# A fused FFT and two MLP layers on one core: row buffers and load order of the prefix, a squared gate, and the split of the first tile's sum one slot later

## The chip, the cores and the metric

The kernel runs on one core of a Trainium2 chip. TensorE multiplies matrices (here PE, with weight loads as PEld), VectorE (DVE), ScalarE (ACT) and GpSimd (POOL) work elementwise, and SyncE's queue (SP) issues all transfers. The metric is the device time of one execution in microseconds, the median of three runs.

## What is computed

`x` is (2, 3008, 256) in fp32. The reference takes the real part of a two-dimensional FFT over sequence and columns, and sends its 6016 rows through two MLPs of width 2048:

```python
X = np.fft.fft(np.fft.fft(x, axis=1), axis=2).real       # attention stand-in
h = X @ w_in1                                            # 256 -> 2048
g = np.where(h >= 1, h, np.where(h <= -1, 0.0, (h + 1) ** 2 / 4))
y = g @ w_out1                                           # 2048 -> 256
h2 = y @ w_in2
g2 = np.maximum(0.01 * h2, h2)
out = g2 @ w_out2
```

## The kernel before

**Numbers.** Each fp32 product is made of three matmuls on a high and a low part (`_hi`, `_lo`, type fp32r): hi x hi, hi x lo, lo x hi. The high part is a rounded copy made by ScalarE; the low part is the difference, made by VectorE (for the second layer's activation by GpSimd, `split_g2`, line 426). The column FFT is folded into the first weight matrix (`fold_w`, `fold_out`), in four quarters; one row of that product, the "alternating sums", leaves through `m_row` (line 688) to DRAM (`store_m`) and comes back spread over the partitions as `w1m` (`load_m`).

**Stages.** The sequence FFT is a first stage of 16 chunks (`stage1`, eight before the slots and eight inside the first ones), which goes through a DRAM scratch (`store_stage1`, `load_z`), and a second stage for each tile (`stage2`, with `fold_z` and `edge` ahead of it). There are 12 tiles of up to 512 columns, and each has 16 blocks of 128 hidden units: 192 units, one a slot.

**Slots.** Every engine runs the same loop over slots `g`, each with its own list of work in a fixed order, and they meet in semaphores. On TensorE a slot of the steady loop is `hidden2` (h2 of unit g-19), `sum1` (adds unit g-3 to the first layer's output in two PSUM banks), `sum2` (adds unit g-20 to the second's), at some slots `stage2` for the next tile, and `hidden1` (h of unit g). In slots 0 to 19 (up to `LAG_A2`), the prologue, the order is `hidden2`, `hidden1`, a `stage1` of the second batch in odd slots from 3 to 17, a `fold_w` in slots 1, 2, 4 and 6, `sum1` and `stage2`. In the prologue units alternate between the banks `p_eo` and `p_h2`; from slot 19 on there is only `p_eo`, so `hidden1(g)` waits until VectorE has read unit g-1 (`h1_done`, line 617).

**VectorE and ScalarE.** In VectorE's slot `g`, unit g-1 becomes `e_full` (line 893) and the two halves of `h` (lines 914, 916). Unit g-2 passes the gate: ScalarE computes a = relu(h/2 + 1/2) (`upper`, line 737), VectorE h = max(h, a) (line 898) and then min(a, 1) * h (line 925). Unit g-3 is split (`split_g1`, lines 729 and 865). For the second layer ScalarE makes 0.01 * h2 (line 746), VectorE the max (line 871) and ScalarE the high part (line 753). At slots 16, 32, ... the next tile's input is split (`split_x1`); at slots 18, 34, ... the finished sum of a tile is split into `y1_hi` and `y1_lo` (lines 779, 932), which `hidden2` of the next slot needs. Weights of the first output matrix are split in slots of `WO_SLOT`, those of the second layer in slots of `W2_SLOT`; the first quarter of `wo` is split ahead of slot 0.

**SP.** One queue carries every transfer in the order of the code, and a wait in it holds all behind it. `m_row` is one row: the copy of quarter t waits until the store of quarter t-1 has landed (line 687).

Of the kernel before, what the change touches and what calls it, by code (L numbers as in the profile page):

```python
# [40 lines left out]
def fft_mlp_mlp(nc, x, w_in1, w_out1, w_in2, w_out2, f47, twid, coltf, out):  # L41
# [5 lines left out]
    with ctx:  # L47
# [611 lines left out]
        def _(act):  # L659
# [94 lines left out]

            def slot(g, j):
# [8 lines left out]
                if g % FB == 4 and g >= LAG_B2 + FB:
# [4 lines left out]
                    nc.scalar.copy(y_out[:, 0:2, :].rearrange("p r d -> p (r d)"), p_y2[0][:]).then_inc(y2_act, 1)  # L769
                if 0 <= n2 < UNITS:  # L770
                    leaky(n2, j)
                if g % FB == 2 and FB < g < UNITS + FB:
                    tile = g // FB - 1
                    act.wait_ge(b1_done, FB * (tile + 1 + j))
                    if tile > 0:
                        act.wait_ge(a2_done, FB * (tile + j))
                    for d in range(2):
                        w = cols2(tile * FB)
                        nc.scalar.copy(y1_hi[:, d, 0:w], p_y1[d][:, 0:w]).then_inc(y1_hi_done, 1)  # L779
# [26 lines left out]
        def _(dve):  # L806
# [191 lines left out]
```

## Time and profile before

| | |
|---|---|
| runs (3) | 1025.94 us median, 1024.07 to 1027.97 |
| profiled execution | 1026.06 us |
| its span | 1024.2 us |
| TensorE busy | 1005.7 us (98%) |
| VectorE busy | 780.0 us (76%) |
| ScalarE busy | 512.8 us (50%) |
| mean granted TensorE clock | 0.991 |

The span runs from the first to the last instruction; the time of the execution is 1.9 us longer. Busy times are unions of instruction times on an engine. Matmul ends are modelled, so that where TensorE runs without a break its rows overlap, and it is the starts that tell the time of a piece of work. The granted clock is a share of 2.4 GHz; 0.50 is 1.2 GHz.

### The profile page before, as it was taken

How to read it: one execution, taken by the hardware profiler on the slowest of the kernel's cores; microseconds unless marked ns; L12 is line 12 of the kernel's file. 1: busy time of each engine (PE TensorE's matmuls, PEld its weight loads, DVE VectorE, ACT ScalarE, POOL GpSimd, SP SyncE). 2: the span in 40 equal slices, each digit the busy share in tenths (PEclk: the TensorE clock that was granted, in tenths of full speed). 3: DMA queues.
4: the chain of work that ended last, by engine and by line, in shares of the span. 5: the costliest groups of instructions: out<-in, count | busy, mean ns of one | idle time of the engine just before them, and what ended most of it. 6: DMA issues, size and time to landing. Idle time of an engine off the chain costs nothing.

```text
span 1024.2 us, 17766 instructions
## 1 busy us (share of the span) xinstructions
PE 1005.7 (98%) x6018; PEld 883.7 (86%) x6018; DVE 780.0 (76%) x1503; ACT 512.8 (50%) x920; POOL 232.4 (23%) x184
## 2 busy tenths in 40 slices
PE   9799899999999999999999999999999999999997
PEld 4576788888888888888889889889888888889997
DVE  1699788877877877877887787787787787786654
ACT  4355555544544544544554554454554454454443
POOL 1000122222222222222222222222222222223210
PEclk9899999999999999999999999999999999999999
DMA  8872310100100100010010010010010010010000
GB/s 212 283 213 72 90 61 6 52 2 5 53 1 0 26 31 0 5 51 0 5 51 0 5 52 0 5 51 0 5 51 0 5 51 0 0 26 1 2 21 16
DMA packets 25243, 38.62 MB, mean 38 GB/s; under 512 B 3471, under 2 KB 16666, under 8 KB 25214
## 3 DMA queue, kind: packets, MB, share of 16 engines
q1 hardware_dynamic: 25214, 38.25, 13.2%
q8 instruction: 16, 0.26, 0.1%
q14 instruction: 13, 0.11, 0.0%
HBM read 25.76 MB, written 12.47 MB: 37 GB/s over the span
## 4 chain that ended last, share of the span: by engine, by line
PE 96%; DVE 1%; DMA 1%; ACT 0%; SPq 0%; issue 0%; DVEq 0%
PE p_h L448 25%; PE p_y2a L448 14%; PE p_y2b L448 14%; PE p_eo L448 14%; PE p_y1a L448 13%; PE p_y1b L448 13%; PE p_so L448 2%; PE p_se L448 1%; DMA alternating_sums<-m_row 0%; DMA x_raw<-x 0%; DVE h L898 0%; DVE g_lo L865 0%; DMA stage_scratch<-wraw 0%; DVE e_full L893 0%; DVE y_lo L932 0%
## 5 line engine op out<-in xcount | busy, mean ns | idle before, releaser
L426 POOL TENSOR_TENSOR g_lo<-g,g_hi 128x512 fp32r<-128x512 f32 x176 | 228.6, 1299 | 751.3 <-DVE g_lo L865 749.3
L746 ACT ACTIVATE g<-p_h 128x512 f32<-128x512 f32 (+1 forms) x184 | 109.1, 593 | 257.8 <-PE p_h L448 257.8
L893 DVE SCALAR_TENSOR_TENSOR e_full<-xm,w1m,p_eo 128x256 f32<-128x256 f32 x183 | 87.9, 480 | 176.5 <-PE p_eo L448 176.4
L753 ACT CAST g_hi<-g 128x512 fp32r<-128x512 f32 (+1 forms) x192 | 117.7, 613 | 182.0 <-DVE g L871 182.0
L925 DVE SCALAR_TENSOR_TENSOR h<-a,h 128x512 f32<-128x512 f32 (+1 forms) x192 | 158.4, 825 | 0.0
L737 ACT ACTIVATE a<-h,half 128x512 f32<-128x512 f32 (+1 forms) x192 | 137.0, 713 | 16.5 <-DVE h L916 16.4
L448 PE MATMUL p_h<-y_hi,wi_hi 128*128 128x512 f32 (+1 forms) x368 | 144.3, 392 | 0.8 <-ACT y_hi L779 0.8
L448 PE MATMUL p_h<-y_hi,wi_lo 128*128 128x512 f32 (+1 forms) x368 | 144.0, 391 | 0.0
L448 PE MATMUL p_h<-y_lo,wi_hi 128*128 128x512 f32 (+1 forms) x368 | 142.3, 392 | 0.0
L871 DVE TENSOR_TENSOR g<-p_h,g 128x512 f32<-128x512 f32 (+1 forms) x184 | 125.4, 681 | 8.8 <-ACT g L746 7.9
L898 DVE TENSOR_TENSOR h<-h,a 128x512 f32<-128x512 f32 (+1 forms) x192 | 130.0, 677 | 1.1 <-ACT a L737 1.1
L865 DVE TENSOR_TENSOR g_lo<-h,g_hi 128x512 fp32r<-128x512 f32 (+1 forms) x192 | 130.1, 677 | 0.6 <-ACT g_hi L729 0.6
L729 ACT CAST g_hi<-h 128x512 fp32r<-128x512 f32 (+1 forms) x192 | 114.5, 596 | 0.0
L448 PE MATMUL p_y2a<-wo_hi,g_hi 128*128 128x256 f32 x384 | 99.0, 280 | 0.7 <-ACT g_hi L753 0.7
L448 PE MATMUL p_y2a<-wo_lo,g_hi 128*128 128x256 f32 x384 | 99.7, 281 | 0.0
L448 PE MATMUL p_y2b<-wo_hi,g_hi 128*128 128x256 f32 x368 | 96.1, 282 | 0.0
L448 PE MATMUL p_y2b<-wo_lo,g_hi 128*128 128x256 f32 x368 | 95.8, 282 | 0.0
L448 PEld LDWEIGHTS p_h<-y_hi,wi_lo 128*128 128x128 f32 x368 | 69.2, 188 | 14.8
L448 PE MATMUL p_y1a<-g_hi,wo_hi 128*128 128x512 f32 (+1 forms) x192 | 79.8, 415 | 0.0
L448 PEld LDWEIGHTS p_y2a<-wo_hi,g_hi 128*128 128x128 f32 x384 | 72.3, 188 | 8.0 <-ACT g_hi L753 0.9
L448 PEld LDWEIGHTS p_y2a<-wo_lo,g_hi 128*128 128x128 f32 x384 | 72.2, 188 | 6.6
L448 PE MATMUL p_y2a<-wo_hi,g_lo 128*128 128x256 f32 x384 | 77.5, 283 | 0.0
(126 smaller groups left out, 2127.9 us busy)
## 6 DMA issues: line engine op xcount, KB each, us to landing
z<-stage_scratch SPq DMA_DIRECT2D x24, 256.0 KB, 3.2
out<-y_out SPq DMA_DIRECT2D x46, 128.0 KB, 2.3
x_raw<-x SPq DMA_DIRECT2D x16, 256.0 KB, 6.4
tw<-twid SPq DMA_DIRECT2D x24, 128.0 KB, 3.0
stage_scratch<-s SPq DMA_DIRECT2D x8, 384.0 KB, 3.1
wi_raw<-w_in SPq DMA_DIRECT2D x4, 512.0 KB, 6.9
wo_raw<-w_out SPq DMA_DIRECT2D x4, 512.0 KB, 8.9
wraw<-w_in SPq DMA_DIRECT2D x4, 512.0 KB, 4.8
```

The lines of the kernel that those rows point to most:

```text
L426: nc.gpsimd.tensor_tensor(g2_lo[l2 % 2][:, 0:w], g2[l2 % 2][:, 0:w], f32(g2_hi[l2 % 2][:, 0:w]), ALU.subtract).then_inc(g2_lo_done, 1)
L448: return nc.tensor.matmul(ps, lhsT, rhs, start=start, stop=stop, skip_group_check=skip)
L729: nc.scalar.copy(g1_hi[l % 2][:, 0:w], h1[l % 4][:, 0:w]).then_inc(g1_hi_done, 1)
L737: nc.scalar.activation(a1[m % 2][:, 0:w], h1[m % 4][:, 0:w], ACT.Relu, bias=half[:], scale=0.5).then_inc(a1_done, 1)
L746: nc.scalar.mul(g2[n2 % 2][:, 0:w], h2_bank(n2)[:, 0:w], 0.01).then_inc(leak_done, 1)
L753: nc.scalar.copy(g2_hi[n2 % 2][:, 0:w], g2[n2 % 2][:, 0:w]).then_inc(g2_hi_done, 1)
L865: nc.vector.tensor_tensor(g1_lo[l % 2][:, 0:w], h1[l % 4][:, 0:w], f32(g1_hi[l % 2][:, 0:w]), ALU.subtract).then_inc(g1_lo_done, 1)
L871: nc.vector.tensor_tensor(g2[n2 % 2][:, 0:w], h2_bank(n2)[:, 0:w], g2[n2 % 2][:, 0:w], ALU.max).then_inc(g2_done, 1)
L893: nc.vector.scalar_tensor_tensor(e_full[n % 2][:], xm[:], w1m[:, f:f + 1], eo_bank(n)[:, 0:PAIRS], ALU.mult, ALU.add).then_inc(e_done, 1)
L898: nc.vector.tensor_tensor(h1[m % 4][:, 0:w], h1[m % 4][:, 0:w], a1[m % 2][:, 0:w], ALU.max).then_inc(top_done, 1)
L925: nc.vector.scalar_tensor_tensor(h1[m % 4][:, 0:w], a1[m % 2][:, 0:w], 1.0, h1[m % 4][:, 0:w], ALU.min, ALU.mult).then_inc(g1_done, 1)
```

## The change

`m_row` gets two rows with a semaphore each. `store_m(0)` goes ahead of the stage-1 stores, `load_wi(3)` ahead of `load_m(1)`, and the loads of x chunks 12 to 15 and of `wo` quarters 2 and 3 move into SP's slots 6 to 9. The first `wo` quarter is split in slot 1. The gate becomes max(h, min(a^2, 1)): ScalarE squares `a` in place (`square`), and VectorE's first max is gone. In VectorE's slots up to 19, `halves` stands ahead of the splits. The split of tile 0's sum moves from slot 18 to slot 19 on both engines, and there the second layer's first max comes after the gate.

```diff
-WO_SLOT = {5: 1, 9: 2, 13: 3}
+WO_SLOT = {1: 0, 5: 1, 9: 2, 13: 3}
...
             def store_m(t):
                 sp.wait_ge(m_done, t + 1)
-                sp.dma_start(m_dram[:, t * 512:(t + 1) * 512], m_row[:]).then_inc(m_out, 16)
+                sp.dma_start(m_dram[:, t * 512:(t + 1) * 512], m_row[:, t % 2, :]).then_inc(m_out[t % 2], 16)
...
-            for c in range(2):
-                store_stage1(c)
             store_m(0)
+            store_stage1(0)
             load_wi(2)
+            store_stage1(1)
             load_m(0)
             load_wo(0)
             store_m(1)
             store_stage1(2)
+            load_wi(3)
             load_m(1)
-            load_wi(3)
...
-            load_wo(2)
-            for c in range(NCH + 4, 2 * NCH):
-                load_x(c)
-                if c == NCH + 5:
-                    load_wo(3)
... (SP's slot, ahead of load_w2)
+                if 6 <= g < 10:
+                    load_x(NCH + g - 2)
+                if g in (6, 8):
+                    load_wo(g // 2 - 1)
... (ScalarE)
-                    if t > 0:
-                        act.wait_ge(m_out, 16 * t)
-                    nc.scalar.copy(m_row[:], p_fold[t == 1][1][0:1, :]).then_inc(m_done, 1)
+                    if t > 1:
+                        act.wait_ge(m_out[t % 2], 16 * (t // 2))
+                    nc.scalar.copy(m_row[:, t % 2, :], p_fold[t == 1][1][0:1, :]).then_inc(m_done, 1)
...
+            def square(m, j):
+                w = cols2(m)
+                act.wait_ge(q1_done, m + 1 + FB * j)
+                nc.scalar.activation(a1[m % 2][:, 0:w], a1[m % 2][:, 0:w], ACT.Square).then_inc(a1_done, 1)
...
                 if 0 <= l < UNITS:
                     split_g1(l, j)
+                if 0 <= m < UNITS:
+                    square(m, j)
...
+                if g == LAG_A2:
+                    split_y1(0, j)
                 if 0 <= n2 < UNITS:
                     leaky(n2, j)
-                if g % FB == 2 and FB < g < UNITS + FB:
...
+                if g % FB == 2 and LAG_A2 < g < UNITS + FB:
+                    split_y1(g // FB - 1, j)
... (VectorE)
-                if 0 <= m < UNITS:
-                    dve.wait_ge(a1_done, m + 1 + FB * j)
-                    w = cols2(m)
-                    nc.vector.tensor_tensor(h1[m % 4][:, 0:w], h1[m % 4][:, 0:w], a1[m % 2][:, 0:w],
-                                            ALU.max).then_inc(top_done, 1)
+                if 0 <= n < UNITS and g <= LAG_A2:
+                    halves(n, j)
                 if 0 <= l < UNITS:
                     split_g1(l, j)
...
+                if 0 <= n < UNITS and g > LAG_A2:
+                    halves(n, j)
+                if g == LAG_A2:
+                    split_y1(0, j)
+                if 0 < n2 < UNITS:
                     maximum(n2, j)
...
                 if 0 <= m < UNITS:
-                    dve.wait_ge(top_done, m + 1 + FB * j)
+                    dve.wait_ge(a1_done, m + 1 + FB * j)
                     w = cols2(m)
                     nc.vector.scalar_tensor_tensor(h1[m % 4][:, 0:w], a1[m % 2][:, 0:w], 1.0, h1[m % 4][:, 0:w],
-                                                   ALU.min, ALU.mult).then_inc(g1_done, 1)
+                                                   ALU.min, ALU.max).then_inc(g1_done, 1)
+                if n2 == 0:
+                    maximum(n2, j)
```

`halves` holds the two instructions of lines 914 and 916 as they were, and `split_y1` those of lines 779 and 932 with their waits.

## Rows read from the trace of the kernel before

**Rows 1.** The page, the chain that ended last, by engine.
```profile
PE 96%; DVE 1%; DMA 1%; ACT 0%; SPq 0%; issue 0%; DVEq 0%
```
**Rows 2.** Busy time by stretch: PE, PEld, DVE, ACT, POOL, clock, DMA, GB/s.
```profile
80.00:90.00 10.00, 9.88 (x45) 6.61 (x43) 10.00 (x21) 7.10 (x12) 0.00 (x0) 1.00 0.26 79
400.00:800.00 400.00, 400.00 (x2469) 358.34 (x2468) 316.89 (x604) 199.70 (x359) 103.93 (x80) 1.00 0.07 18
```
**Rows 3.** The same by half microseconds, where the clock changes.
```profile
32.50:33.00 0.50, 0.47 (x4) 0.50 (x5) 0.50 (x2) 0.00 (x0) 0.00 (x0) 0.89 0.49 139
43.00:43.50 0.50, 0.50 (x2) 0.19 (x1) 0.50 (x2) 0.00 (x0) 0.00 (x0) 0.87 0.99 393
...
94.00:94.50 0.50, 0.50 (x5) 0.50 (x5) 0.50 (x3) 0.06 (x1) 0.00 (x0) 0.83 1.12 195
...
107.50:108.00 0.50, 0.00 (x0) 0.00 (x0) 0.50 (x2) 0.00 (x0) 0.00 (x0) 0.98 0.59 176
111.00:111.50 0.50, 0.50 (x3) 0.40 (x2) 0.50 (x3) 0.50 (x1) 0.00 (x0) 0.60 0.00 0
```
**Rows 4.** Timeline, prefix: start, us, engine, line, instruction [idle before <-releaser].
```profile
27.70 0.69 ACT L685 ACTIVATE w1o_hi<-p_h,c_raw 128x512 fp32r<-128x512 f32 x1 [1.13 <-PE p_h L448]
30.33 0.57 ACT L688 COPY m_row<-p_h 1x512 f32<-1x512 f32 x1 [1.94 <-DMA alternating_sums<-m_row]
31.01 0.75 DVE L828 SCALAR_TENSOR_TENSOR w1o_lo<-p_h,c_raw,w1o_hi 128x512 fp32r<-128x512 f32 x1 [3.72 <-ACT m_row L688]
32.53 0.76 PE L448 MATMUL p_se<-tw,zf 128*128 128x64 f32 x4 [4.86 <-DVE zf L818]
```
**Rows 5.** Landing of tile 0's z; the slowest kind of load.
```profile
DMA to landing us min/median/max: 2.6/3.1/3.5
...
wo_raw<-w_out SPq DMA_DIRECT2D x4, 512.0 KB, 8.9
```
**Rows 6.** Timeline, TensorE: first matmul of slots 13 to 18, then slots 19 to 21.
```profile
81.10 0.28 PE L448 MATMUL p_h<-xe_hi,w1e_hi 128*128 128x256 f32 x1
...
84.90 0.28 PE L448 MATMUL p_eo<-xe_hi,w1e_hi 128*128 128x256 f32 x1
...
87.48 0.39 PE L448 MATMUL p_h<-xe_hi,w1e_hi 128*128 128x256 f32 x1
...
92.23 0.36 PE L448 MATMUL p_eo<-xe_hi,w1e_hi 128*128 128x256 f32 x1 [0.67 <-ACT xo_hi L712]
...
96.95 0.41 PE L448 MATMUL p_h<-xe_hi,w1e_hi 128*128 128x256 f32 x1
...
101.11 0.28 PE L448 MATMUL p_eo<-xe_hi,w1e_hi 128*128 128x256 f32 x1
...
104.13 0.47 PE L448 MATMUL p_h<-y_hi,wi_hi 128*128 128x512 f32 x1 [0.77 <-ACT y_hi L779]
...
108.22 0.58 PE L448 MATMUL p_eo<-xe_hi,w1e_hi 128*128 128x256 f32 x1 [2.35 <-DVE h L916]
...
111.85 0.40 PE L448 MATMUL p_h<-y_hi,wi_hi 128*128 128x512 f32 x1
...
116.77 0.40 PE L448 MATMUL p_h<-y_hi,wi_hi 128*128 128x512 f32 x1
```
**Rows 7.** Timeline, VectorE in slot 12.
```profile
78.60 0.70 DVE L898 TENSOR_TENSOR h<-h,a 128x512 f32<-128x512 f32 x1
79.20 0.70 DVE L865 TENSOR_TENSOR g_lo<-h,g_hi 128x512 fp32r<-128x512 f32 x1
```
**Rows 8.** Timeline, ScalarE: the table, a slot's Relu and Cast, a weight split.
```profile
0.75 1.28 ACT L677 ACT_TABLE_LOAD   x1 [0.75 <-PEq L989]
...
97.90 0.72 ACT L737 ACTIVATE a<-h,half 128x512 f32<-128x512 f32 x1 [1.28 <-DVE h L916]
98.53 0.60 ACT L729 CAST g_hi<-h 128x512 fp32r<-128x512 f32 x1
...
109.32 1.04 ACT L719 CAST wi_hi<-wraw 128x1024 fp32r<-128x1024 f32 x1
```

More of the change, by code:

```diff
@@ L82, in fft_mlp_mlp @@
         early = ExitStack()
-        c_raw, f_raw, m_row = sb("c_raw", [P, 2, CW], F32), sb("f_raw", [P, P], F32), sb("m_row", [1, 512], F32)
+        c_raw, f_raw, m_row = sb("c_raw", [P, 2, CW], F32), sb("f_raw", [P, P], F32), sb("m_row", [1, 2, 512], F32)
         x_raw = [sb(f"x_raw{i}", [P, CH, D], F32, early) for i in range(6)]
@@ L116, in fft_mlp_mlp @@
         fold_done, fold_hi, fold_lo = sem("fold_done"), sem("fold_hi"), sem("fold_lo")
-        m_done, m_out, m_in = sem("m_done"), sem("m_out"), [sem(f"m_in{t}") for t in range(QUARTERS)]
+        m_done, m_out, m_in = sem("m_done"), [sem("m_out0"), sem("m_out1")], [sem(f"m_in{t}") for t in range(QUARTERS)]
         z_in, t_in = [sem("z_in0"), sem("z_in1")], [sem("t_in0"), sem("t_in1")]
@@ L753, in split_g2, with split_y1 @@
                 nc.scalar.copy(g2_hi[n2 % 2][:, 0:w], g2[n2 % 2][:, 0:w]).then_inc(g2_hi_done, 1)
+            def split_y1(tile, j):
+                act.wait_ge(b1_done, FB * (tile + 1 + j))
+                if tile > 0:
+                    act.wait_ge(a2_done, FB * (tile + j))
+                for d in range(2):
+                    w = cols2(tile * FB)
+                    nc.scalar.copy(y1_hi[:, d, 0:w], p_y1[d][:, 0:w]).then_inc(y1_hi_done, 1)
             def slot(g, j):
@@ L769, in slot @@
                     nc.scalar.copy(y_out[:, 0:2, :].rearrange("p r d -> p (r d)"), p_y2[0][:]).then_inc(y2_act, 1)
+                if g == LAG_A2:
+                    split_y1(0, j)
                 if 0 <= n2 < UNITS:
                     leaky(n2, j)
-                if g % FB == 2 and FB < g < UNITS + FB:
[L773 to L779, printed above, removed]
+                if g % FB == 2 and LAG_A2 < g < UNITS + FB:
+                    split_y1(g // FB - 1, j)
                 if g % FB == 12 and g < UNITS - FB:
@@ L872, in maximum, with halves @@
                                         ALU.max).then_inc(g2_done, 1)
+            def halves(n, j):
+                h, e, p0 = h1[n % 4], e_full[n % 2], ROWS - cols2(n)
+                dve.wait_ge(e_done, n + 1 + FB * j)
+                nc.vector.tensor_tensor(h[:, 0:PAIRS], e[:], eo_bank(n)[:, PAIRS:ROWS], ALU.add)
+                nc.vector.tensor_tensor(h[:, ROWS - 1 - p0:PAIRS - 1:-1], e[:, p0:PAIRS],
+                                        eo_bank(n)[:, PAIRS + p0:ROWS], ALU.subtract).then_inc(h1_done, 1)
             def split_g2(n2):
@@ L881, in split_g2, with split_y1 @@
                                         ALU.subtract).then_inc(g2_lo_done, 1)
+            def split_y1(tile, j):
+                for d in range(2):
+                    dve.wait_ge(y1_hi_done, 2 * (tile + j) + d + 1)
+                    w = cols2(tile * FB)
+                    nc.vector.tensor_tensor(y1_lo[:, d, 0:w], p_y1[d][:, 0:w], f32(y1_hi[:, d, 0:w]),
+                                            ALU.subtract).then_inc(y1_lo_done, 1)
             def slot(g, j):
                 n, m, l, n2 = g - 1, g - 2, g - LAG_B1, g - LAG_A2
-                h, f = h1[n % 4], n % FB
+                f = n % FB
                 if 0 <= n < UNITS:
@@ L922, in slot @@
                 if 0 <= m < UNITS:
-                    dve.wait_ge(top_done, m + 1 + FB * j)
+                    dve.wait_ge(a1_done, m + 1 + FB * j)
                     w = cols2(m)
                     nc.vector.scalar_tensor_tensor(h1[m % 4][:, 0:w], a1[m % 2][:, 0:w], 1.0, h1[m % 4][:, 0:w],
-                                                   ALU.min, ALU.mult).then_inc(g1_done, 1)
-                if g % FB == 2 and FB < g < UNITS + FB:
-                    tile = g // FB - 1
-                    for d in range(2):
-                        dve.wait_ge(y1_hi_done, 2 * (tile + j) + d + 1)
-                        w = cols2(tile * FB)
-                        nc.vector.tensor_tensor(y1_lo[:, d, 0:w], p_y1[d][:, 0:w], f32(y1_hi[:, d, 0:w]),
-                                                ALU.subtract).then_inc(y1_lo_done, 1)
+                                                   ALU.min, ALU.max).then_inc(g1_done, 1)
+                if n2 == 0:
+                    maximum(n2, j)
+                if g % FB == 2 and LAG_A2 < g < UNITS + FB:
+                    split_y1(g // FB - 1, j)
                 if half_tile(g, 7, 10) is not None:
```

15 lines of the change are left out of this document (3 added, 12 removed).

## The prediction

> **What bounds the kernel now.** I read the page first, then the busy times by stretch, then the timeline of the first 120 us. The chain that ended last is TensorE for 96% of the span, and from 400 to 800 us TensorE is busy in all of it, while VectorE works 317 us of 400 and ScalarE 200 [rows 1, 2]. So once the loop runs, the change can move instructions between ScalarE and VectorE and win nothing; it can only lose, if one of them became longer than TensorE's slot. What can be won lies before 117 us. There VectorE is full (10.00 of 10 us between 80 and 90, ScalarE 7.10, and TensorE has begun to lose time, 9.88) [rows 2]. One more thing is to be seen in the same view: the granted clock falls from 2.4 to 1.2 GHz (0.50) after each long wait of TensorE, at about 33, 94 and 108 us, and each time the matmuls behind it take up to double time [rows 3].
>
> **The measure of a slot.** A slot of the loop is 116.77 - 111.85 = 4.92 us [rows 6]. It holds 12 matmuls of 512 columns and 18 of 256, 10,752 columns, so 0.457 ns a column. `hidden1` (6 x 256) is 0.70 us, `sum1` (6 x 512) 1.40 us, so an even slot of the prologue (units 12 and later, no fold) needs 2.10 us of TensorE. An odd one, with a stage-1 product, took 84.90 - 81.10 = 3.80 us without a wait [rows 6]. Against these I read the starts of `hidden1`, one a slot (slot 13 is 81.10, slot 14 84.90, and so on) [rows 6]:
> - slot 14: 87.48 - 84.90 = 2.58, lost 0.48; slot 15 by the same measure should end at 91.28 and ended near 91.40: 0.6 lost together.
> - slot 16: its matmuls should start at 91.40 and `hidden1` starts at 92.23 and then waits for the low half of the split too; slot 17 starts at 96.95. 5.55 us for 2.10, lost 3.45, some 1.3 of it by the half clock from 94 us [rows 3].
> - slot 17: 101.11 - 96.95 = 4.16, lost 0.36 (still half clock at its start).
> - slot 18: `sum1` ends at 101.11 + 2.10 = 103.21; `hidden2(0)` starts at 104.13, after ScalarE's split of tile 0's sum.
> - `hidden2(0)` takes 1.4 us, to about 105.6, and `hidden1(19)` starts at 108.22: 2.6 us, of which the row puts 2.35 down to `h`, VectorE line 916. VectorE had stood behind the split of the sum and only then ran slot 19.
> - 111.85 - 108.22 = 3.63 us for 2.10: 1.53 lost to half clock between 108 and 111.3 [rows 3, 6].
>
> **The change, part by part.**
> *Row buffers.* The second copy into `m_row` waits on ScalarE until the first row's store has landed: ScalarE is done with `w1o_hi` at 27.70 + 0.60 = 28.30 and starts the copy at 30.33; VectorE's `w1o_lo` waits 3.72 us for it, `zf` follows, and TensorE starts stage 2 at 32.53 after 4.86 us of nothing [rows 4]. With a row of its own the copy starts at 28.30: 2.03 us earlier. What is late next? `z`: issued from 23.8, landed 2.6 to 3.5 us after issue, so by 27.8 [rows 5], half a microsecond before ScalarE and 1.8 before VectorE (`w1o_lo` then 28.98, `zf` 29.65). So all of the 2.03 us reaches TensorE: stage 2 starts at 30.5. Term: -2.0.
> *Load order.* The row's store goes ahead of two stores of stage 1, `wi(3)` ahead of the second row's load, and four x loads and two wo loads move from ahead of the slots into slots 6 to 9. SP carries all of it; what is behind it are store and load of the rows and the z and tw loads of tile 1, which get earlier. The moved loads are issued near 54 (x 12, wo 2) and 60 to 65 us (x 14, wo 3, x 15) by SP's waits in those slots, and are wanted at about 73, 66, 86, 80 and 90 us. The slowest kind of load takes 8.9 us [rows 5]. Hidden under at least 2 us of slack everywhere; term 0, and 0 to +1 as bounds.
> *Squared gate.* `max` (128x512) leaves VectorE: 79.20 - 78.60 = 0.60 us of its time a slot [rows 7]. ScalarE gets a `Square` of 128x512. Nothing in the trace is a Square; the nearest are Relu, same shape, SBUF to SBUF, 0.72 us with 0.63 to the next start, and Cast with 0.60 [rows 8]. I take 0.62 of ScalarE's time; bounds 0.5 and 0.72. In the loop VectorE goes from 79% to 67% and ScalarE from 50% to 62% of a slot, both beside TensorE: 0. The new chain gate, cast, square, gate is 0.70 + 0.52 + 0.72, about 2.0 us with the hand-overs, against a slot of 2.10 to 3.80 in pairs of 5.90 us. In the prologue VectorE's slot is 0.6 us shorter, so it stops lagging: slot 14 and 15 give back 0.6. ScalarE now has the fuller queue: 2 x (0.63 + 0.52 + 0.62) + 1.0 for two stage-1 copies (96x512, by the Cast row) + 1.0 for a weight split [rows 8] = 5.5 of 5.90.
> *Slot 16.* Without the lag of VectorE, ScalarE can take up unit 14 at 86.4 (times shifted by the 2.0, TensorE's slot 16 is then due at 88.8), casts, squares and finishes `xo_hi` at 88.8; VectorE finishes `xo_lo` near 89.65 where TensorE wants it at 89.1 (its own slot-16 work queued in the order of the code, each at the durations of [rows 7, 8]). So 0.6 us stay lost in place of 3.45: -2.85. No wait this short was followed by half clock, so slot 17 gives its 0.36 too.
> *Split of the sum one slot later.* The last `sum1` of tile 0 still ends before the split can start: the 0.9 us before `hidden2(0)` and its 1.4 stay. But `halves(18)` now stands ahead of the split on VectorE, so `hidden1(19)` follows `hidden2(0)` at once: -2.6. With the wait goes the half clock behind it: -1.5.
> *First max behind the gate.* Its price shows one slot on. `hidden2(0)` has drained 0.3 us after `hidden1(19)` starts; with 0.6 for ScalarE's 0.01 multiple and 0.7 for the max, `maximum(0)` ends at 1.6. Then come on ScalarE the cast of g2 (0.5), the weight split of slot 19 (1.04, 0.95 to the next [rows 8]), Relu (0.63) and `g1_hi(17)` (0.6): 4.4 us after `hidden1(19)`. `sum1(17)` wants it 2.10 + 1.40 = 3.5 us after. Term +0.85, bounds 0 and +1.5.
> Sum: -2.03 - 0.60 - 2.85 - 0.36 - 2.60 - 1.53 + 0.85 = -9.1 us.
> *Clock at the start.* The wait ahead of stage 2 shrinks by 2.0, from 4.86 to about 2.9 us. The wait at 105.6 of 2.6 us was followed by half clock, so I expect it here too; but the low stretch that now begins just as stage 2 does (32.9 to 43.2) [rows 3] may begin somewhat later. Bounds: 0, and 4.6 us if it does not come at all (2.6 of the 5.2 us of stage 2, and 2.0 of what lies from 38.5 to 43.2). I take 0.5.
> The profiled execution took 1026.06 us (1024.2 of span, 1.9 around it), the median of the runs 1025.94; 1026.06 - 9.1 - 0.5 = 1016.5.
>
> **The rivals.**
> *The clock stays up.* If 2.9 us of waiting are not enough, or the fall comes only when stage 2 is mostly done, 2 to 4.6 us more are won: 1012 to 1015, say 1013.5. For it: the 0.93 us at 103.2 had no fall behind it, and the fall at 33 came 5.4 us after TensorE's last matmul. Against: 2.6 us sufficed at 108, and two shorter waits of together 2 us at 94.
> *ScalarE takes VectorE's place in the prologue.* 5.5 of 5.90 us leaves 0.4 a pair, and slots 15 to 19 add the x split (0.65), copies and weight splits. With a Square at 0.72 and each hand-over a tenth longer, ScalarE is 0.3 late a pair over four pairs; x1 then arrives 1 to 2 us late and the half clock returns behind it. It gives back 1.2 + 1.5 + 1.3 = 4: 1020.5.
> *The change does not shorten the path.* VectorE's lag was harmless before slot 14 (TensorE ran 3.80 us slots), and if the waits at 91 and 105 us simply move to `y_hi` and `g_hi`, only the 2.0 of the row buffer and 1 to 2 of the rest remain: 1022.5.
> *Slower: Square needs another table.* ScalarE loads its table once, in 1.28 us, for Copy and Relu [rows 8]. Were Square in a different set, each slot would load twice: 0.63 + 3 x 0.52 + 0.62 + 2 x 1.28 = 5.4 us a slot against 4.92, +0.5 over 176 slots, and +2.3 over 17 prologue slots: 1026 - 9 + 88 + 39 = 1144. With one load a slot (4.1 us) the loop would still hide it; it decides from the second. The Trainium skill (ScalarE: Activation LUTs, "Table sets: the hidden batching unit") names relu, copy, identity and abs as functions that every set carries, and Square is not in that list. It also prices a switch at about 2.66 us with its drain ("What ACT_TABLE_LOAD costs"), by which, as an estimate, a slot would be 8.1 us and the kernel near 1640; the trace agrees with the 1283 ns of the load itself, and no run here shows the drain. Against the rival: Square is a cheap function of the kind that has shared one load here so far.
>
> **How the numbers follow.** Forecast (fall of the clock at or shortly after the start of stage 2, sum as above) 0.50; clock stays up 0.22; ScalarE binds the prologue 0.16; path not shortened 0.08; table 0.04. Forecast and clock rival together reach down to 1012.5, the ScalarE rival up to 1020.8; what lies outside is the table, most of the unshortened path and the far end of the clock: range 1012.5 to 1020.8. Around the likeliest alone it would be 1015 to 1018.2. 0.5% is 5.1 us, about what a measurement tells from no change: faster by more than that is all below 1020.8, 0.50 + 0.22 + 0.13 = 0.85; the same 0.11; slower 0.04.
>
> **What would show it.** The copy into `m_row` from `p_h` at 28.3 with no idle time before it, and stage 2 at 30.5. `hidden1(16)` at 88.8 with a wait under 1 us. `hidden1(19)` within 0.3 us of the end of `hidden2(0)`. `sum1(17)` waiting 0.5 to 1 us for ScalarE's `g_hi`. No half clock at 94 and 108. Slots of 4.92 us afterwards. VectorE's busy time down by 192 x 0.70 = 134 us or a little less, ScalarE's up by 110 to 140. A second table load, ScalarE over 9 tenths anywhere, or a loop slot above 4.92 would prove me wrong; so would a TensorE that waits for `x_raw` or `wo_raw`.

## The result, and the profile after

The changed kernel takes 1015.65 us (median of 4 executions, 1015.28 to 1017.17) against 1025.3 us (median of 4, 1024.07 to 1027.97): a ratio of 0.990, interval 0.989 to 0.992. The forecast was 1016.5. The profiled execution took 1015.36 us, 1.9 us more than its span.

The page of the changed kernel: the span, the busy time of each engine (us, share, instructions), the chain by engine, and the group of the Squares (out<-in, busy and mean ns, idle before).
```profile
span 1013.5 us, 17766 instructions
...
PE 999.6 (99%) x6018; PEld 878.7 (87%) x6018; DVE 655.8 (65%) x1311; ACT 612.9 (60%) x1112; POOL 232.5 (23%) x184
...
PE 97%; DVE 1%; ACT 1%; DMA 0%; issue 0%; SPq 0%; ACTq 0%; DVEq 0%
...
L741 ACT ACTIVATE a<-a 128x512 f32<-128x512 f32 (+1 forms) x192 | 119.2, 621 | 0.0
```
The shares and the time are unlike each other. VectorE lost 124 us of work and ScalarE gained 100, and the chain is TensorE as before [rows 1]. VectorE has 16% less to do and the kernel is 1% faster.

The timeline of the changed kernel up to stage 2 (start us, duration us, engine, line, instruction, [idle before <-releaser]) answers to [rows 4].
```profile
6.80 2.05 PE L447 MATMUL p_y1a<-x_raw,f_raw 128*128 128x512 f32 x2 [0.96 <-DMA x_raw<-x]
...
11.33 1.02 PE L447 MATMUL p_y2b<-x_raw,f_raw 128*128 128x512 f32 x2
...
22.49 1.88 PE L447 MATMUL p_se<-wi_raw,c_raw 128*128 128x512 f32 x4
...
29.55 0.69 ACT L684 ACTIVATE w1o_hi<-p_h,c_raw 128x512 fp32r<-128x512 f32 x1 [1.13 <-PE p_h L447]
...
30.14 0.56 ACT L687 COPY m_row<-p_h 1x512 f32<-1x512 f32 x1
...
32.32 0.63 PE L447 MATMUL p_se<-tw,zf 128*128 128x64 f32 x4 [2.80 <-DVE zf L827]
...
36.06 0.35 PE L447 MATMUL p_eo<-xe_hi,w1e_hi 128*128 128x256 f32 x1 [0.83 <-ACT xo_hi L711]
```
`m_row` is copied right behind `w1o_hi`, with no idle time, and TensorE waits 2.80 us where it waited 4.86. Yet stage 2 starts at 32.32, only 0.21 us before its old 32.53: everything ahead of it is 1.85 us later. The reason is in the first row. A pair of 512-column products of stage 1 took 2.05 us there and 1.02 at 11.33, although the column of the granted clock reads 1.00 through all of it; the first `fold_w` starts at 22.49, in the profile of before at 20.64. And behind stage 2's start something went the other way: its first four matmuls took 0.63 us (0.76 before), and `hidden1(0)` comes 3.74 us after it, 5.96 in the profile of before. The two rows of the kernel before that this compares with, the first `fold_w` and `hidden1(0)`:
```profile
20.64 1.88 PE L448 MATMUL p_se<-wi_raw,c_raw 128*128 128x512 f32 x4
...
38.49 0.55 PE L448 MATMUL p_eo<-xe_hi,w1e_hi 128*128 128x256 f32 x1 [0.83 <-ACT xo_hi L712]
```

The busy time from 33 to 34 us in the changed kernel shows why. The columns are those of [rows 2], and the granted clock is the third from the end.
```profile
33.00:34.00 1.00, 1.00 (x11) 1.00 (x11) 0.00 (x0) 0.00 (x0) 0.00 (x0) 1.00 0.82 328
```
The granted clock is 1.00 behind the wait of 2.80 us. In the kernel before it was 0.50 from 32.9 to 43.2 [rows 3].

The timeline of TensorE in slots 13 to 21 of the changed kernel: the first matmul of `hidden1` in slots 13 to 19, of `hidden2` in slots 19 to 21, and what waits (as [rows 6]).
```profile
76.83 0.28 PE L447 MATMUL p_h<-xe_hi,w1e_hi 128*128 128x256 f32 x1
...
80.64 0.28 PE L447 MATMUL p_eo<-xe_hi,w1e_hi 128*128 128x256 f32 x1
...
82.72 0.28 PE L447 MATMUL p_h<-xe_hi,w1e_hi 128*128 128x256 f32 x1
...
86.98 0.36 PE L447 MATMUL p_eo<-xe_hi,w1e_hi 128*128 128x256 f32 x1 [0.28 <-ACT xo_hi L711]
...
88.01 0.39 PE L447 MATMUL p_eo<-xe_lo,w1e_hi 128*128 128x256 f32 x1 [0.56 <-DVE xo_lo L859]
...
89.98 0.28 PE L447 MATMUL p_h<-xe_hi,w1e_hi 128*128 128x256 f32 x1
...
93.78 0.28 PE L447 MATMUL p_eo<-xe_hi,w1e_hi 128*128 128x256 f32 x1
...
96.80 0.47 PE L447 MATMUL p_h<-y_hi,wi_hi 128*128 128x512 f32 x1 [0.77 <-ACT y_hi L764]
...
98.49 0.28 PE L447 MATMUL p_eo<-xe_hi,w1e_hi 128*128 128x256 f32 x1
...
100.58 0.40 PE L447 MATMUL p_h<-y_hi,wi_hi 128*128 128x512 f32 x1
...
102.80 0.50 PE L447 MATMUL p_y1a<-g_hi,wo_hi 128*128 128x512 f32 x1 [0.68 <-ACT g_hi L727]
...
106.42 0.40 PE L447 MATMUL p_h<-y_hi,wi_hi 128*128 128x512 f32 x1
```
Differences of these starts against those of [rows 6] divide the gain between the two profiled executions:

| stretch | before | after | difference | forecast |
|---|---|---|---|---|
| start to first `fold_w` | 20.64 | 22.49 | +1.85 | none |
| last fold to stage 2 (TensorE's wait) | 4.86 | 2.80 | -2.06 | -2.03 |
| stage 2 to slot 13, less the wait | 48.57 | 44.51 | -4.06 | -0.5 |
| slots 14 to 16 | 12.05 | 9.34 | -2.71 | -3.45 |
| slot 17 | 4.16 | 3.80 | -0.36 | -0.36 |
| slot 18 to `hidden2(0)` | 3.02 | 3.02 | 0 | 0 |
| `hidden2(0)` to `hidden1(19)` | 4.09 | 1.69 | -2.40 | -2.60 |
| `hidden1(19)` to slot 20 | 3.63 | 2.09 | -1.54 | -1.53 |
| slot 20 | 4.92 | 5.84 | +0.92 | +0.85 |
| slot 21 to the end of the span | 907.43 | 907.08 | -0.35 | 0 |

The sum is -10.7 us, as the spans say (1024.2 and 1013.5). It is the difference of one execution of each kernel, and the experiments below show that some of its terms differ from execution to execution of one kernel: the first, the third, and a part of the second and of those from slot 14 on. The loop is untouched: the row of `e_full`, in which VectorE waits for TensorE, has 248.8 us of idle time where before it had 176.5, so what VectorE saved it stands idle.

### The profile page after: what moved, and what is told of

The parts are those of the page before. It is cut to its first block, busy times and chain, and to the rows that moved or that the text cites. A ratio compares the mean times of both kernels' runs of the same rounds, so it can differ in the third digit from the quotient of the medians.

```text
span 1013.5 us, 17766 instructions
## 1 busy us (share of the span) xinstructions
PE 999.6 (99%) x6018; PEld 878.7 (87%) x6018; DVE 655.8 (65%) x1311; ACT 612.9 (60%) x1112; POOL 232.5 (23%) x184
## 4 chain that ended last, share of the span: by engine, by line
PE 97%; DVE 1%; ACT 1%; DMA 0%; issue 0%; SPq 0%; ACTq 0%; DVEq 0%
PE p_h L447 26%; PE p_y2a L447 14%; PE p_y2b L447 14%; PE p_eo L447 14%; PE p_y1a L447 13%; PE p_y1b L447 13%; PE p_so L447 2%; PE p_se L447 1%; DMA x_raw<-x 0%; DVE g_lo L873 0%; DVE g L879 0%; DVE h L886 0%; DVE wo_lo L843 0%; DVE e_full L915 0%; DVE h L942 0%
## 5 line engine op out<-in xcount | busy, mean ns | idle before, releaser
L915 DVE SCALAR_TENSOR_TENSOR e_full<-xm,w1m,p_eo 128x256 f32<-128x256 f32 x183 | 87.8, 480 | 248.8 <-PE p_eo L447 248.8
L942 DVE SCALAR_TENSOR_TENSOR h<-a,h 128x512 f32<-128x512 f32 (+1 forms) x192 | 130.1, 678 | 0.0
L741 ACT ACTIVATE a<-a 128x512 f32<-128x512 f32 (+1 forms) x192 | 119.2, 621 | 0.0
```

Source lines behind the costliest of these rows:

```text
L741: nc.scalar.activation(a1[m % 2][:, 0:w], a1[m % 2][:, 0:w], ACT.Square).then_inc(a1_done, 1)
L915: nc.vector.scalar_tensor_tensor(e_full[n % 2][:], xm[:], w1m[:, f:f + 1], eo_bank(n)[:, 0:PAIRS], ALU.mult, ALU.add).then_inc(e_done, 1)
L942: nc.vector.scalar_tensor_tensor(h1[m % 4][:, 0:w], a1[m % 2][:, 0:w], 1.0, h1[m % 4][:, 0:w], ALU.min, ALU.max).then_inc(g1_done, 1)
```

## The experiments

Each ratio is against the kernel before, run on the same chip beside it (medians 1026.0 to 1026.5 us), with its 95% interval. "Changed" is the changed kernel, 1015.65. It was not run again beside them, and the kernel before took 1025.3 beside it; so a difference of a median to that of changed can be off by about 1 us. Differences of starts in two traces are free of that, but tell of one execution each.

**Three parts alone.** `e1` has the row buffers and the load order of the prefix and the first `wo` split in slot 1, and nothing else of the change. `e2` has the squared gate alone (in short form, without waits and column ranges):
```diff
-    nc.vector.tensor_tensor(h, h, a, ALU.max)
+    nc.scalar.activation(a, a, ACT.Square)        # ScalarE's slot, behind split_g1
-    scalar_tensor_tensor(h, a, 1.0, h, ALU.min, ALU.mult)
+    scalar_tensor_tensor(h, a, 1.0, h, ALU.min, ALU.max)
```
`e3` has the order of the slots alone: `halves` ahead of the splits up to slot 19, the split of tile 0's sum in slot 19, and the first max of the second layer behind the gate.

> The kernel before with the two row buffers, the new load order and the first wo split in slot 1, and nothing else. My theory: the copy into m_row no longer waits, stage 2 starts 2.0 us after it could only before, and TensorE carries that to the end: 2.0 us faster than before, 2 to 4 more in executions whose clock stays at 2.4 GHz through stage 2; near 1022.5. VectorE's lag at slots 14 to 19 stays as it was. Rival (path not shortened): VectorE was as late as TensorE, the 2 us are given back at slot 16, 1025.

Measured: 1020.62 us, 0.994 (0.992 to 0.996): 5.9 us faster, where 2.0 were expected and 2 to 4 more only if the clock stays up. The profiled execution took 1022.04. In it stage 2 starts 1.92 us earlier than before (30.61), and the half clock came behind it but rose again sooner, so that stage 2 to slot 8 took 31.30 us for 32.95.

> The kernel before with the squared gate alone. My theory: VectorE's slot in the prologue is 0.6 us shorter, so slots 14 and 15 give back 1.0 and slot 16 some 2.5 with the half clock behind it, but the wait at slot 19 (2.6) and its half clock (1.5) stay, as VectorE still stands behind the split of the sum: 3.5 us faster, 1021.8. ScalarE's busy time +119, VectorE's -130. Rival (ScalarE takes VectorE's place): x1 is late on ScalarE instead, under 1.5 us faster, 1024. Rival (the slot-19 wait was VectorE's lag, not the order): it goes too, 7.5 us faster, 1018.

Measured: 1022.51 us, 0.996 (0.994 to 0.997), close to the 1021.8 expected. In its trace slots 14 to 16 take 9.36 us (12.05 before, 9.34 in changed) and slot 17 3.81, and `hidden1(19)` still waits 2.15 us for `h`, with half clock behind it.

> The kernel before with only the split of tile 0's sum in slot 19, halves ahead of the splits up to slot 19, and the first max behind the gate; old gate, old prefix. My theory: the 2.4 us before hidden1(19) and the 1.5 of half clock behind them go, slots 14 to 18 stay as they were: 3.9 us faster, or 3 with the late g_hi(17) of slot 20, 1022. Rival (VectorE's lag rules): VectorE is 2 us behind at slot 19, the wait moves to y_lo, under 1.5 us faster.

Measured: 1025.62 us, 1.000 (0.998 to 1.001). The expectation was 3.6 us off, and the trace says where. TensorE (and one row of ScalarE) in `e3`:
```profile
64.30 0.20 ACT L664 COPY zf<-z 128x4 f32<-128x4 f32 x1 [5.04 <-DMA z<-stage_scratch]
...
64.72 0.28 PE L448 MATMUL p_eo<-xe_hi,w1e_hi 128*128 128x256 f32 x1
...
66.73 0.50 PE L448 MATMUL p_y1a<-g_hi,wo_hi 128*128 128x512 f32 x1 [1.14 <-ACT g_hi L729]
...
70.10 0.36 PE L448 MATMUL p_h<-xe_hi,w1e_hi 128*128 128x256 f32 x1
...
106.34 0.47 PE L448 MATMUL p_h<-y_hi,wi_hi 128*128 128x512 f32 x1 [0.77 <-ACT y_hi L761]
...
108.16 0.28 PE L448 MATMUL p_eo<-xe_hi,w1e_hi 128*128 128x256 f32 x1
...
110.25 0.39 PE L448 MATMUL p_h<-y_hi,wi_hi 128*128 128x512 f32 x1
...
116.36 0.40 PE L448 MATMUL p_h<-y_hi,wi_hi 128*128 128x512 f32 x1
```
The last four rows are the mechanism as forecast: `hidden1(19)` 1.82 us after `hidden2(0)` (4.09 before), the next slot start 2.09 behind it (3.63 before). So the moved split does what was said. The gain is eaten elsewhere: slot 8 takes 70.10 - 64.72 = 5.38 us for 2.90 before, because ScalarE stood 5.04 us for the `z` of tile 1, with `g_hi` queued behind it and TensorE behind `g_hi`; and slot 20 takes 6.11 for 4.92. In the kernel before, ScalarE stood for the same `z` too, but TensorE did not wait for it:
```profile
62.97 0.20 ACT L664 COPY zf<-z 128x4 f32<-128x4 f32 x1 [2.94 <-DMA z<-stage_scratch]
```

**Parts taken out of the changed kernel.** `e4` is the changed kernel with the old gate (the diff of `e2` reversed); `e11` is the changed kernel with the loads of x 12 to 15 and `wo` 2 and 3 back ahead of the slots:
```diff
+            load_wo(2)
+            for c in range(NCH + 4, 2 * NCH):
+                load_x(c)
+                if c == NCH + 5:
+                    load_wo(3)
...
-                if 6 <= g < 10:
-                    load_x(NCH + g - 2)
-                if g in (6, 8):
-                    load_wo(g // 2 - 1)
```

> The changed kernel with the old gate (relu on ScalarE, max and min-multiply on VectorE). My theory: what slots 14 to 17 gave back is lost again, 3.5 us, and VectorE is also late at slot 19, 0.5: 4 us slower than the changed kernel, 1019.5. Rival (the gate is worth nothing once halves stand first): within 1 us of the changed kernel, 1016. No kernel of this call should differ from 4.92 us a slot in the loop.

Measured: 1018.17 us, 0.9925 (0.990 to 0.995), so 2.5 us above changed, for 4 expected. The traces say more. In `e4` the products at the head ran at full speed (first `fold_w` at 20.72 and not 22.49), and the clock stayed up in both. From the first `fold_w` to the end `e4` is 4.7 us longer than changed: 0.5 in slot 8, 1.9 in slots 14 to 16, 1.45 ahead of `hidden1(19)`, the rest in small parts. The old gate costs slots 14 to 18 what it did: starts at 82.32 (slot 15), 86.50, 90.69 and 94.50 against 82.72, 86.98, 89.98 and 93.78, then `hidden2(0)` waits 1.03 us for `y_lo`.

> The changed kernel with only the loads of x 12 to 15 and wo 2, 3 back ahead of the slots. New theory (late z): z again near 60 us, while TensorE is then at slot 8 some 2 to 4 us earlier than before; slot 8 is 3 to 5 us too long: 1019.5. Rival (loads' order worth 0): 1015.7.

Measured: 1018.48 us, 0.994 (0.992 to 0.996), 2.8 us above changed. The profiled execution took 1018.21, 2.9 above that of changed, and most of it is not the loads. Its head and its wait ahead of stage 2 are those of changed (stage 2 at 32.30), but its clock fell to 0.50 in stage 2. Slot 8 starts at
```profile
63.62 0.28 PE L448 MATMUL p_eo<-xe_hi,w1e_hi 128*128 128x256 f32 x1
```
which is 31.32 us behind stage 2, and 28.90 in changed: 2.42 us by the clock. Slot 8 itself takes 3.35 us for 2.89: 0.46, where 3 to 5 were expected. From slot 9 on the two are alike within 0.1 us.

**The prefix cut in two.** `e9` is `e1` with those loads left where they were (rows, store order and `wo` split only); `e10` is the kernel before with nothing but the loads moved.

> The kernel before with the two row buffers, the row's store first, wi(3) ahead of load_m(1) and wo split in slot 1, but with the loads of x 12 to 15 and wo 2, 3 ahead of the slots as before. New theory (late z): stage 2 starts 2 us earlier, but SP issues tile 1's z behind those loads and the landing of m(2) behind their bytes, near 60 us as before; ScalarE stands in slot 7 for it, some 5 us, and slot 8 of TensorE gives the 2 us back: 0 to 1 us faster than before, 1025.5. Rival (my prediction's: the loads' order is worth 0): as e1, 1020.6.

Measured: 1023.3 us, 0.998 (0.996 to 0.999), 2.7 us faster, between the 0 to 1 expected and the 5.4 of the rival.

> The kernel before with only the loads of x 12 to 15 and wo 2, 3 moved into SP's slots 6 to 9. New theory (late z): ScalarE's wait of 2.9 us for z in slot 7 goes, and with it what it costs in executions in which z lands later than in the profiled one; TensorE did not wait in that one: 0 to 2 us faster, 1025. Late z also says that e9 and e10 together are worth less than e1 (5.9). Rival (additive): e9 and e10 add up to 5.9.

Measured: 1023.9 us, 0.998 (0.997 to 0.999), 2.1 us faster. Here too the trace does not put the gain to the loads. The profiled execution, the fastest of twelve that reach up to 1027.7, has slot 8 as before (2.89); its gain is 0.9 us up to stage 2, where nothing of the edit has been issued yet, and 3.1 us from slot 14 on, most of it because the half clock behind the waits of slots 16 and 19 did not come. By medians `e9` and `e10` add up to 4.8 us for the 5.9 of `e1`; the intervals are too wide to tell that from a plain sum.

The waits of `e9` and of `e11` between 50 and 75 us (instruction <- releaser: total us, count, longest) have the same row:
```profile
ACT zf L664 <- DMA z<-stage_scratch: 3.7, 1, 3.7
```
```profile
ACT zf L664 <- DMA z<-stage_scratch: 3.9, 1, 3.9
```
In `e10`, `e1` and the changed kernel it is not there (0.3 us in the latter). With the loads ahead of the slots, `z` of tile 1 lies behind 2.5 MB of queued transfers; with TensorE earlier it is wanted before it has landed. Slot 8 of `e9` takes 3.44 us, of `e11` 3.35, of `e10` 2.89. So the load order is a cover for the gains ahead of slot 8, and what it covers in the profiled executions of `e9` and `e11` is 0.5 us; in `e3` it was 2.5, and in `e6` below it is 6.5. The medians say 2.1 (`e10`) and 2.8 (`e11`), but of what the two profiled executions differ by, most is the clock. `e11` also has executions at 1022.9 and 1024.2 beside four at 1018.0 to 1018.7. No trace of those was kept, so what the load order is worth in a typical execution stays open.

**The clock.** `e5` is the changed kernel, `e6` the kernel before, each with six matmuls of zeros into a bank that stage 2 overwrites, in TensorE's wait ahead of stage 2:
```diff
+            pe.wait_ge(fold_lo, 2)
+            for i in range(6):
+                mm(p_se[:, 0:PAIRS], xm[:, 0:P], xm[:], start=True, stop=True)
             stage2(0, 0, 0, True)
```

> The changed kernel with six matmuls of zeros (128x256, fp32) in TensorE's wait between the folds and stage 2; they add nothing to the result. My theory: executions of the changed kernel fall in two kinds, by whether the clock halves in stage 2; filled, it never does, so the median goes to the level of the best, 1015.3 or a little below, with less scatter (0.5 us). Rival: the scatter comes from elsewhere (transfers at the start), and filling does nothing or costs up to 0.5 us.

Measured: 1013.64 us, 0.989 (0.987 to 0.990), 2.0 us below changed and below each of its four executions, where the level of the best, 1015.3, was expected. Stage 2 to `hidden1(0)` on TensorE:
```profile
30.51 0.63 PE L447 MATMUL p_se<-tw,zf 128*128 128x64 f32 x4 [0.21 <-issue]
...
34.25 0.36 PE L447 MATMUL p_eo<-xe_hi,w1e_hi 128*128 128x256 f32 x1 [0.83 <-ACT xo_hi L714]
```
3.74 us, at full clock, as in the changed kernel's profile. So the 1.7 us between these two profiled executions are not the clock behind the wait. They lie at the head: the first `fold_w` starts at 20.68 here and at 22.49 in changed. What the six matmuls are worth is seen beside `e7` below, where the clock fell.

> The kernel before with the same six matmuls in its 4.9 us wait. My theory: half clock from 33 to 43 us is the price of the wait, about 4.5 us beside the wait itself; filled for 2.6 of 4.9 us it falls in few executions or none: 3 to 4.5 us faster than before, 1021.5. Rival: what TensorE gains there VectorE and ScalarE do not follow, and under 1 us reaches the end.

Measured: 1026.84 us, 1.001 (1.000 to 1.002). Nothing of the cost of the low clock came out, where 3 to 4.5 us were expected, although the clock stayed up in the profiled execution and stage 2 to slot 8 took 29.48 us for 32.95. The timeline of `e6` says why; SPq rows are the issues of SyncE's queue.
```profile
62.18 0.34 SPq L268 DMA_DIRECT2D w1m<-alternating_sums  x1
...
62.72 0.28 PE L448 MATMUL p_eo<-xe_hi,w1e_hi 128*128 128x256 f32 x1
...
63.04 0.40 SPq L279 DMA_DIRECT2D z<-stage_scratch  x1
...
65.85 0.20 ACT L667 COPY zf<-z 128x4 f32<-128x4 f32 x1 [7.46 <-DMA z<-stage_scratch]
...
68.28 0.80 PE L448 MATMUL p_y1a<-g_hi,wo_hi 128*128 128x512 f32 x1 [4.70 <-ACT g_hi L732]
...
72.08 0.36 PE L448 MATMUL p_h<-xe_hi,w1e_hi 128*128 128x256 f32 x1
```
TensorE starts slot 8 at 62.72 instead of 65.48, 2.8 us early. But SP issues `z` of tile 1 only at 63.04, since it holds the load of the third row's spread copy (62.18) until that row's store has landed behind the bulk loads. ScalarE stands 7.46 us for it, TensorE 4.70, and slot 8 takes 9.36 us for 2.90. In the changed kernel the same two issues are:
```profile
51.78 0.42 SPq L268 DMA_DIRECT2D w1m<-alternating_sums  x1
...
52.31 0.63 SPq L279 DMA_DIRECT2D z<-stage_scratch  x1
```
They are 10.4 and 10.7 us earlier. So in the kernel before, what is gained ahead of slot 8 is at risk until the queue is sped up: here all of it was lost.

**The price of slot 20.** `e7` is the changed kernel with ScalarE's weight split of slot 19 ahead of the second layer's 0.01 multiple, so that it fills the time in which ScalarE would wait for `hidden2(0)`:
```diff
                 if g == LAG_A2:
                     split_y1(0, j)
+                    split_w2(w2_job(g))
                 if 0 <= n2 < UNITS:
                     leaky(n2, j)
...
-                if w2_job(g) is not None:
+                if w2_job(g) is not None and g != LAG_A2:
                     split_w2(w2_job(g))
```

> The changed kernel with ScalarE's weight split of slot 19 (1.04 us) moved ahead of the first 0.01 multiple, into the 1.54 us in which ScalarE waits for p_h. My theory: sum1(17) waits for g_hi(17) because that cast stands behind the weight split; it is then ready 0.95 us earlier, and the 0.9 us that slot 20 is too long goes: 0.9 faster, 1014.8. Rival: g_hi(17) is held by the first max and the gate on VectorE, which now also wait, and nothing moves.

Measured: 1016.61 us, 0.991 (0.989 to 0.992), 1.0 us above changed where 0.9 below was expected. Its timeline and one window:
```profile
30.46 1.09 PE L447 MATMUL p_se<-tw,zf 128*128 128x64 f32 x4 [2.80 <-DVE zf L828]
...
36.75 0.55 PE L447 MATMUL p_eo<-xe_hi,w1e_hi 128*128 128x256 f32 x1 [0.83 <-ACT xo_hi L711]
...
102.77 0.39 PE L447 MATMUL p_h<-y_hi,wi_hi 128*128 128x512 f32 x1
...
107.68 0.40 PE L447 MATMUL p_h<-y_hi,wi_hi 128*128 128x512 f32 x1
```
```profile
33.00:34.00 1.00, 1.00 (x7) 1.00 (x6) 0.00 (x0) 0.00 (x0) 0.00 (x0) 0.50 0.98 375
```
Slot 20 is 4.91 us and no longer 5.84: the edit returned what it should. And the same wait of 2.80 us ahead of stage 2 was here followed by half clock, so that stage 2 to `hidden1(0)` took 6.29 us and not 3.74. The code up to there is the changed kernel's. With the clock as it was in the profile of changed, `e7` would have been faster; as it is, the comparison of the two medians says nothing of slot 20.

`e5` and `e7` were run side by side, both with full speed at the head, and give the price of the clock. From stage 2 to slot 8 `e7` took 32.93 us and `e5` 28.89: 4.0 us. Slot 20 gives back 0.9, which leaves 3.1, and the medians are 3.0 apart. The mean granted clock was 0.998 or more in all twelve executions of the three kernels with the six matmuls in the changed kernel's wait (`e5`, `e8`, `e12`), 0.994 to 0.996 in all four of `e7`, and 0.999, 0.995, 0.999 and 0.994 in those of changed.

**A version that beats both.** `e8` takes `e5` and `e7` together, splits the next tile's input first in slot 16 and puts `hidden1(19)` ahead of `hidden2(0)`. `e12` is `e8` without the last (in short form):
```diff
+                if g == FB:
+                    split_x1(1, False)          # ScalarE ahead of square; VectorE ahead of split_g1
...
-                    hidden2(g, j)
-                    hidden1(g, j)
+                    hidden1(g, j)               # e8 only, at g == LAG_A2
+                    hidden2(g, j)
```

> The changed kernel with the filling matmuls, the early weight split, hidden1(19) ahead of hidden2(0) on TensorE, and in slot 16 the x split ahead of the square on ScalarE and ahead of the g split on VectorE. My theory: 0.9 for slot 20, 0.8 to 1.0 for the wait before hidden2(0), which now has hidden1(19) in it, 0.6 to 0.8 for the two waits of slot 16, 0.5 of clock: 3 us faster than the changed kernel, 1012.6. Rival: the waits pass on to sum1(13) and sum1(16), whose splits come later, and under 1 us stays.

Measured: 1012.70 us, 0.987 (0.986 to 0.989).

> The changed kernel with the filling matmuls, the early weight split of slot 19 and the x split first in slot 16, but hidden1(19) behind hidden2(0) as in the changed kernel. In e8, hidden1(19) first made slot 20 wait for g_hi(17) again, 5.40 us in place of 4.92. Theory: 0.5 us faster than e8, 1012.2. Rival: the 0.8 us before hidden2(0) come back, same as e8, 1012.7.

Measured: 1012.57 us, 0.987 (0.985 to 0.989). The two can't be told apart. In `e8`, `hidden1(19)` now waits 0.92 us for VectorE and slot 20 still costs 5.40 us:
```profile
98.39 0.50 PE L447 MATMUL p_h<-y_hi,wi_hi 128*128 128x512 f32 x1
...
103.79 0.40 PE L447 MATMUL p_h<-y_hi,wi_hi 128*128 128x512 f32 x1
```
In `e12` it is 4.89 us (98.72 to 103.61). Slot 16 is 2.85 us in `e8` (3.00 in changed). Both are about 3 us below changed, and `e12` has one edit less. Of the 2.8 us between the profiled executions of `e12` and of changed, 1.85 is the head and 0.9 slot 20; what slots 15 and 16 gain, 0.6, is lost again around `hidden2(0)`. What else the version is worth is that the mean clock stayed at 0.999 or 1.0 in every execution.

## Why the prediction came out as it did

The time was met to 0.9 us, but not every term of it, and in part by luck.

*Row buffers.* The mechanism is right: the copy, `zf` and `z` as named, and TensorE's wait is 2.80 us in every trace with two rows. The size, -2.06 for -2.03, holds against the one execution that the forecast was read from. That wait ends with the landing of a store, and in other traces with one row it was 4.22 (`e2`), 3.96 (`e3`) and 4.08 (`e10`) for 4.86: against those, two rows are worth 1.2 to 1.4 us.

*Load order, priced at 0.* This question was too narrow. The prediction asked only whether the moved loads would still be in time; they are. It did not ask what they had stood in front of, although it named it: the row's store and load and `z` of tile 1. In the kernel before that `z` was 2.94 us late for ScalarE already and cost TensorE nothing. Gains ahead of slot 8 use up that slack, which `e3` (slot 8 at 5.38 us for 2.90) and `e6` (9.36) show at its plainest. Put back into the changed kernel, the old order costs 0.46 us in slot 8 of the one trace. So the term of the row buffers rested on a cover that the prediction counted as nothing.

*Clock at the start, -0.5.* This is the term that was mis-sized: -4.06 in the profiled execution, near the far bound of 4.6, because the fall of the clock did not come. It is the rival "the clock stays up", and in that execution it happened; by the mean clock it did in one more of the four. In `e7`, with the same wait, it did not. What made the total fit is that the profiled execution also lost 1.85 us at its head, where the first products ran at half speed, a term that stood nowhere. -4.06 + 1.85 = -2.2 net, against -0.5. That the forecast is near is in part a matter of two things it did not have. With the head at full speed and the clock up, as in `e5`, the time is 1013.64, where that rival had said 1013.5.

*Squared gate.* -2.71 for slots 14 to 16 and -0.36 for slot 17 are -3.1 for -3.8. The mechanism is as told (VectorE no longer lags): `e2`, the gate alone, is 4.0 us faster than before and has slots 14 to 17 of the same length, and `e4`, which takes the gate out, is 4.7 us longer behind the head. The term of slot 16 was mis-sized: it left 0.6 us lost over 8.00 us of work in the three slots, and 9.34 - 8.00 = 1.34 are lost, 0.28 of it waiting for `xo_hi` and 0.56 for `xo_lo` by the rows above. Square took 621 ns where 620 was said. ScalarE's busy time rose by 100 us and not by the 110 to 140 named, as a Square starts about 0.54 us ahead of the next instruction and their ends overlap. VectorE's fell by 124, not 134. Besides the max, 0.60 us to the next start [rows 7], its last instruction of the gate became shorter: 825 ns mean with min and multiply on the page of before, 678 with min and max. Why, no run says.

*The table.* No second load: the changed kernel's trace has one row of it, at the start, as [rows 8].
```profile
L676 ACT ACT_TABLE_LOAD x1 | 1.3, 1283 | 0.8 <-PEq L1003 0.8
```
The Trainium skill (ScalarE: Activation LUTs, "Table sets: the hidden batching unit") puts relu and copy in every set, and Square shared the loaded one here: 192 Squares among Relus and Casts, no load between. The prediction's estimate of a kernel near 1640 us for switches of 2.66 us comes to about 1664 by the terms that stand beside it; nothing else was worked out from it.

*Split one slot later, and the half clock behind it.* -2.40 and -1.54 for -2.60 and -1.53. `e3` shows both by themselves in its trace, though its time is that of before. But the half clock does not come behind that wait in every execution: `e10` and `e6` have the same wait of 2.35 us ahead of `hidden1(19)`, and the clock stayed at 1.00 (2.19 and 2.17 us to `hidden2(1)`, not 3.63). The same two have the waits of slot 16 as before, and no half clock behind them (3.51 and 3.53 us, not 4.72). So 1.5 of this term and 1.2 of the gate's are there only where the clock would have fallen.

*First max behind the gate.* +0.92 for +0.85, by the chain that was written down. ScalarE in the changed kernel:
```profile
100.05 0.62 ACT L756 CAST g_hi<-g 128x512 fp32r<-128x512 f32 x1 [0.76 <-DVE g L879]
100.57 1.04 ACT L718 CAST wi_hi<-wraw 128x1024 fp32r<-128x1024 f32 x1
101.52 0.72 ACT L735 ACTIVATE a<-h,half 128x512 f32<-128x512 f32 x1
102.15 0.60 ACT L727 CAST g_hi<-h 128x512 fp32r<-128x512 f32 x1
```
Cast of g2, weight split, Relu, cast of g1, each released by the one before it, and TensorE waits for the last from 102.12 to 102.80. `e7` takes the weight split out of this line and the slot is 4.91 us.

*The rivals.* ScalarE did not become the bound: 60% of the span, and no wait of TensorE for it above 0.83 us in the rows of the changed kernel. That the path is not shortened is false for this change, but it is what happened to one of its parts alone, `e3`.

By medians the path from one kernel to the other is 1026.5, 1020.6 with the prefix (`e1`), 1018.2 with the split (`e4`), 1015.65 with the gate. That is no price list of the parts, since each step also holds what the clock and the head did in four to twelve executions. The traces give the gate 4.7 us in the changed kernel and some 3 alone, and the split 3.8 in `e3`, 1.5 of it clock. The prediction gave the prefix 2.5 of 9.6; what was gained there beyond 1.2 to 2.1 us of wait is the clock in stage 2, which stayed up in two of six traces with two rows and a wait of 2.80 us, and in none of four with one row.

## What to carry to other kernels

When a wait is taken out early in a kernel, follow every buffer that the next stages take from a queue and ask whether it lands that much earlier too: here gains ahead of slot 8 were lost again in part (`e9`, `e11`, 0.5 us) or whole (`e6`) until the loads in front of `z` moved. A move of transfers is priced by what they stood in front of, not only by whether they themselves are still in time. And read a difference of two profiles stretch by stretch before believing a total: two effects of TensorE's speed that vary from one execution to the next were worth 1.85 us (at the head) and 2.4 to 4.0 us (behind the wait), as much as any edit here.

## What the runs showed of the hardware

The same wait of 2.80 us, ahead of the same stage 2, was followed by a granted clock of 1.00 in the changed kernel and of 0.50 (1.2 GHz) in `e7`, there for about 10 us in which TensorE had work, at a cost of 6.29 - 3.74 = 2.55 us from stage 2 to `hidden1(0)` alone. Over all traces (starts of TensorE, us):

| kernels | wait ahead of stage 2 | stage 2 to slot 8 |
|---|---|---|
| before, `e2`, `e3`, `e10` | 4.86, 4.22, 3.96, 4.08 | 32.94 to 32.98, clock fell |
| `e7`, `e9` | 2.80 | 32.93, 32.98, clock fell |
| `e1`, `e11` | 2.80 | 31.30, 31.32, clock fell, for a shorter time |
| changed, `e4` | 2.80 | 28.90, 28.89, clock stayed |
| `e6` (six matmuls on zeros) | 1.39 | 29.48, clock stayed |
| `e5`, `e8`, `e12` (six matmuls on zeros) | 0.21 | 28.89 to 28.90, clock stayed |

So behind 2.80 us it fell in four traces of six, and behind 3.96 us and more in all four. What decides it behind the same wait stays open.

At the head of the kernel, too, the first products of stage 1 ran at half speed for longer in some executions than in others: the first fold starts at 22.49 in changed, 22.47 in `e11` and 22.23 in `e6`, and at 20.5 to 20.8 in the other eleven traces. The Trainium skill (TensorE: Matmul & The Clock Gate, "What's actually happening") says that the number of slow matmuls at a start varies from run to run of one kernel; these traces agree, with the 1.85 us.

Six matmuls on zeros in the wait held the clock in all four traces that have them. They did not take out the scatter: `e8` had executions within 1012.66 to 1012.86, but `e5` had one at 1015.64 beside three at 1013.6 to 1013.7, and `e12` one at 1014.18 beside three at 1012.5 to 1012.6, steps of about the size of the one at the head, though no trace of them was kept. The changed kernel's lie between 1015.28 and 1017.17.

The store of one row of 2 KB landed, by the load that waits for it, 11.0 us after its issue in `e6` (issued 51.14, load at 62.18), behind the bulk loads. With the loads moved it was 6.8 us in changed (44.94 to 51.78) and 3.2 in `e7` (45.72 to 48.95). Its size told nothing of its time.
